# Turning the attention probabilities on VectorE and ScalarE instead of TensorE, in the three later passes

**Profiler page.** How to read it: one execution, slowest core, us unless ns; L and a number is a source line. 1 busy time by engine, 2 the same in 40 slices (tenths; PEclk the granted TensorE clock), 3 DMA queues, 4 the chain that set the end, 5 groups by cost and what they waited for, 6 DMA issues and landing times.

```text
span 1321.2 us, 25070 instructions
## 1 busy us (share of the span) xinstructions
PE 1294.2 (98%) x9792; PEld 1160.1 (88%) x9792; DVE 691.1 (52%) x1213; ACT 556.4 (42%) x1147; POOL 251.1 (19%) x333
## 2 busy tenths in 40 slices
PE   5999999999999999999999999999999999999998
PEld 4898889889988997889889898999999989899997
DVE  7759246824863455755545644543643443434434
ACT  4533333423332436655555545444633333333332
POOL 5412111210221145500000000004920111001110
PEclk9999999999999999999999999999999999999999
DMA  9224302420431149445446434327623553245521
GB/s 314 68 73 126 124 0 72 131 88 1 113 97 44 47 129 317 153 176 184 144 175 207 160 134 179 144 90 275 225 95 145 208 208 124 102 190 208 194 96 47
DMA packets 107533, 185.12 MB, mean 140 GB/s; under 512 B 46433, under 2 KB 54753, under 8 KB 107169
## 3 DMA queue, kind: packets, MB, share of 16 engines
q1 hardware_dynamic: 96624, 148.19, 33.4%
q0 software_dynamic: 10800, 35.40, 7.2%
HBM read 112.77 MB, written 70.78 MB: 139 GB/s over the span
## 4 chain that ended last, share of the span: by engine, by line
PE 92%; DVE 4%; ACT 1%; DMA 1%; issue 1%; POOL 1%; SPq 1%; DVEq 0%; ACTq 0%
PE ps L1212 20%; PE ps L1213 19%; PE ps L1214 19%; PE ps L1394 9%; PE ps L1393 9%; PE ps L1392 9%; PE ps L1254 1%; PE ps L1229 1%; DMA qk_in<-in_qkv 1%; PE ps L1239 1%; PE ps L1383 1%; PE ps L1371 1%; POOL c1w L724 1%; PE ps L1314 1%; PE ps L1313 1%
## 5 line engine op out<-in xcount | busy, mean ns | idle before, releaser
L1392 PE MATMUL ps<-u_items,c1w 128*128 128x256 f32 x848 | 239.8, 283 | 1.2 <-POOL c1w L724 1.2
L1394 PE MATMUL ps<-u_items,c1w 128*128 128x256 f32 x848 | 239.9, 283 | 0.0
L1393 PE MATMUL ps<-u_items,c1w 128*128 128x256 f32 x848 | 239.8, 283 | 0.0
L1212 PE MATMUL ps<-c,hid 128*128 128x512 f32 x576 | 228.8, 397 | 0.0
L1213 PE MATMUL ps<-c,hid 128*128 128x512 f32 x576 | 227.2, 395 | 0.0
L1214 PE MATMUL ps<-c,hid 128*128 128x512 f32 x576 | 224.5, 390 | 0.0
L1147 DVE TENSOR_TENSOR prods<-prods 128x512 f32<-128x512 f32 x72 | 51.8, 720 | 268.7 <-ACT prods L957 268.7
L1392 PEld LDWEIGHTS ps<-u_items,c1w 128*128 128x128 f32 x848 | 161.7, 191 | 11.8 <-POOL c1w L724 1.6
L1393 PEld LDWEIGHTS ps<-u_items,c1w 128*128 128x128 f32 x848 | 161.7, 191 | 9.2
L1394 PEld LDWEIGHTS ps<-u_items,c1w 128*128 128x128 f32 x848 | 161.7, 191 | 0.0
L1214 PEld LDWEIGHTS ps<-c,hid 128*128 128x128 f32 x576 | 108.3, 188 | 24.8
(11 more groups left out here) (145 smaller groups left out, 2787.8 us busy)
## 6 DMA issues: line engine op xcount, KB each, us to landing
items_d<-u_items SPq DMA_DIRECT2D x63, 512.0 KB, 3.5
u_items<-items_d SPq DMA_DIRECT2D x43, 512.0 KB, 9.3
qk_in<-in_qkv SPq DMA_DIRECT2D x36, 512.0 KB, 4.1
late_items<-items_d SPq DMA_DIRECT2D x20, 512.0 KB, 12.6
zx_raw<-x SPq DMA_DIRECT2D x36, 256.0 KB, 3.1
xu<-x SPq DMA_DIRECT2D x36, 256.0 KB, 3.0
u_d<-xu SPq DMA_DIRECT2D x36, 256.0 KB, 3.2
part_d<-o_sb POOLq DMA_DIRECT2D x36, 256.0 KB, 2.7
```

The lines of the kernel that those rows point to most:

```text
L1212: nc.tensor.matmul(outs, lh, rh, start=first, stop=False)
L1392: nc.tensor.matmul(o, hi, u[:, 0, c], start=first and c == 0, stop=False, skip_group_check=True)
L1393: nc.tensor.matmul(o, hi, u[:, 1, c], start=False, stop=False, skip_group_check=True)
L1394: last = nc.tensor.matmul(o, lo, u[:, 0, c], start=False, stop=stop and c == 1, skip_group_check=True)
```

**Starting point.**

| what | value |
|---|---|
| median of 3 runs | 1324.32 us |
| the profiled execution: its time, its span | 1322.88 us, 1321.2 us |
| TensorE products busy | 1294.2 us (98%) |
| VectorE busy | 691.1 us (52%) |
| ScalarE busy | 556.4 us (42%) |
| GpSimd busy | 251.1 us (19%) |
| TensorE's share of the chain that ended last | 92% |
| VectorE's share of that chain | 4% |

**Task.**

```python
# attention: batch 8, heads 8, 576 tokens, head size 64, chunks of 64
scores = scale * np.matmul(q_c, k_c.transpose(0, 1, 2, 4, 3))
scores = scores - np.max(scores, axis=-1, keepdims=True)
attn = np.exp(scores)
attn = attn / (np.sum(attn, axis=-1, keepdims=True) + 1e-09)
out = np.matmul(attn, v_c)
# gated layer: width 512, inner 1024
h = np.maximum(x @ w_in, 0.0)
u, v = (h[..., :d_ff // 2], h[..., d_ff // 2:])
v_n = (v - mu) / np.sqrt(var + 1e-06)
v_s = np.einsum('ts,bsd->btd', w_spatial, v_n) + b_spatial[None, :, None]
x = (u * v_s) @ w_out
# second layer: rank 32, inner 2048
h = xt @ U @ V
u = x + h.transpose(0, 2, 1)
ch = np.maximum(u @ w_ch1, 0.0) @ w_ch2
return (u + ch).astype(np.float32)
```

**Change tried.** In the three later passes (`first` is false) TensorE no longer transposes the probabilities. Right after normalising, VectorE turns every 32x32 block of the 128x512 tile in its place into a new buffer, `blocks`. ScalarE then copies the whole buffer, and copies four quarters of 32 partitions again with the off-diagonal blocks exchanged. The two heads of a slot stand in another order after this, so the values are loaded by four transfers of 64 partitions in place of three, and the products with the values take other slices. The steps of a pass are laid out anew: the groups of attention steps are placed by columns of product work and over the projections `U` too, and the turn of a tile stands in the group with the next tile's scores, one step before its values.

```diff
@@ def attention_groups():
-        groups += [[s for s in tick if s[0] in ("scores", "values", "exp")], [s for s in tick if s[0] in ("normalise", "turn")]]
-    return [g for g in groups if g]
+        groups += [[(s, tick[s]) for s in ("scores", "values", "turn", "exp") if s in tick],
+                   [(s, tick[s]) for s in ("normalise",) if s in tick]]
+    return groups
+
+COLUMNS_OF = {"u": GN * 12, "spatial": HS * (3 * KC + 2), "y": DM * 12, "gate": 0}
+
+def spread_evenly(products, groups):
+    total = sum(COLUMNS_OF[stage] for stage, _ in products)
+    steps, done, n = [], 0, 0
+    for product in products:
+        while n < len(groups) and n * total <= done * len(groups):
+            steps += groups[n]
+            n += 1
+        steps.append(product)
+        done += COLUMNS_OF[product[0]]
+    return steps + [s for g in groups[n:] for s in g]
@@ def pair_steps():
-    return U + spread(SPATIAL + Y, attention_groups()) + v_steps()
+    return spread_evenly(U + SPATIAL + Y, attention_groups()) + v_steps()
@@ SyncE, load_v, later passes
+                    for c in range(2):
+                        for e in range(2):
+                            rows, other = slice(c * CH, (c + 1) * CH), slice(e * CH, (e + 1) * CH)
+                            sp.dma_start(dst[rows, :, e], src[other, :, c]).then_inc(v_landed[t % 3], 16)
@@ ScalarE, turn
-                    nc.scalar.copy(pt_sb[:], ps[:, 6]).then_inc(turn_copied, 1)
+                    if isinstance(m, int):
+                        nc.scalar.copy(pt_sb[:], ps[:, 6]).then_inc(turn_copied, 1)
+                    else:
+                        pt = pt_sb[:].rearrange("p (h e x q) -> p h e x q", h=KC, e=2, x=2)
+                        nc.scalar.copy(pt, blocks[:]).then_inc(turn_based, 1)
+                        act.wait_ge(turn_based, n - T + 1)
+                        for c in range(2):
+                            for x in range(2):
+                                rows = slice(c * CH + x * HB, c * CH + (x + 1) * HB)
+                                other = slice(c * CH + (1 - x) * HB, c * CH + (2 - x) * HB)
+                                last = nc.scalar.copy(pt[rows, :, :, 1 - x], blocks[other, :, :, x])
+                        last.then_inc(turn_copied, 1)
@@ VectorE, normalise
+                    if not first:
+                        dve.wait_ge(probs_done, n + 1)
+                        dve.wait_ge(turn_copied, n)
+                        nc.vector.transpose(blocks[:].rearrange("p h e x q -> p (h e x q)"),
+                                            p_sb[:, t % 2].rearrange("p h e k -> p (h e k)")).then_inc(turn_done, 1)
@@ TensorE
-                first = isinstance(m, int)
+                first = m == 0
-                elif step == "turn":
+                elif step == "turn" and first:
...
+                                half, v_slot, p_slot = (e ^ c, c, c) if first else (c, e, e ^ c)
+                                rows = slice(half * CH, (half + 1) * CH)
+                                last = nc.tensor.matmul(x_ps[out_rows, c, h], v[rows, h, v_slot], pt[rows, h, p_slot],
                                                         start=True, stop=True)
```

More of the change, by code:

```diff
@@ L31 @@
 CH = 64
+HB = CH // 2
 PAIRS = B // 2
@@ L50 @@
 ITEMS = 7
-ARENA = 212000
+ARENA = 212480
 EPS_LN = 1e-6
@@ L71, in attention_groups @@
     for k in range(T + 2):
-        tick = tick_steps(k, True, False)
-        groups += [[s for s in tick if s[0] in ("scores", "values", "exp")], [s for s in tick if s[0] in ("normalise", "turn")]]
-    return [g for g in groups if g]
+        tick = dict(tick_steps(k, True, False))
+        groups += [[(s, tick[s]) for s in ("scores", "values", "turn", "exp") if s in tick],
[12 more added lines that the diff above has]
+    return steps + [s for g in groups[n:] for s in g]
 def with_u(ticks):
@@ L361, in program @@
         pt_sb = put("pt_sb", [P, DM], F32)
+        blocks = put("blocks", [P, KC, 2, 2, HB], F32)
         ident = put("ident", [P, P], F32)
@@ L403, in program @@
         lv_rem = put("lv_rem", [P, 2, P], F32R)
-        lu_raw = put("lu_raw", [P, KC + 1, R], F32)
+        lu_raw = put("lu_raw", [P, KC + 1, R], F32, place["blocks"])
         lv_raw = put("lv_raw", [P, S], F32, place["zx_h"])
@@ L447, in program @@
             scores_done max_done shift_done exp_done sum_done sume_done recip_done probs_done turn_done turn_copied
-            values_done x_hi x_lo
+            turn_based values_done x_hi x_lo
             v_done v_relu v_stat v_aggr v_vare v_rstd v_norm v_hi v_lo u_done u_relu
@@ L473, in program @@
          scores_done, max_done, shift_done, exp_done, sum_done, sume_done, recip_done, probs_done, turn_done, turn_copied,
-         values_done, x_hi, x_lo,
+         turn_based, values_done, x_hi, x_lo,
          v_done, v_relu, v_stat, v_aggr, v_vare, v_rstd, v_norm, v_hi, v_lo, u_done, u_relu,
@@ L503, in load_v @@
                 src = qkv[m, t, :, 2].rearrange("p (h c d) -> p h c d", h=KC, c=2)
[L504 to L508, removed]
+                dst = v_in[:, t % 3].rearrange("p (h x d) -> p h x d", h=KC, x=2)
+                if first:
+                    sp.dma_start(dst[:, :, 0], src[:, :, 0]).then_inc(v_landed[t % 3], 16)
+                    for e in range(2):
+                        rows, other = slice(e * CH, (e + 1) * CH), slice((1 - e) * CH, (2 - e) * CH)
+                        sp.dma_start(dst[rows, :, 1], src[other, :, 1]).then_inc(v_landed[t % 3], 16)
+                else:
+                    for c in range(2):
+                        for e in range(2):
+                            rows, other = slice(c * CH, (c + 1) * CH), slice(e * CH, (e + 1) * CH)
+                            sp.dma_start(dst[rows, :, e], src[other, :, c]).then_inc(v_landed[t % 3], 16)
             load_qk(0, 0)
@@ L1231, in attention @@
                     last.then_inc(scores_done, 1)
-                elif step == "turn":
-                    if first and t == 0:
+                elif step == "turn" and first:
+                    if t == 0:
                         pe.wait_ge(ident_ready, 1)
                     pe.wait_ge(probs_done, n + 1)
-                    if not (first and n == 0):
+                    if n > 0:
                         pe.wait_ge(x_lo, n)
@@ L1242, in attention @@
                 elif step == "values":
-                    pe.wait_ge(v_landed[t % 3], 48 * (3 * m + t // 3 + 1))
+                    pe.wait_ge(v_landed[t % 3], 48 * (t // 3 + 1) if first else 48 * 3 + 64 * (3 * (m - 1) + t // 3 + 1))
                     pe.wait_ge(turn_copied, n + 1)
@@ L1247, in attention @@
                     pe.sem_inc(pe_waited, 1)
-                    v = v_in[:, t % 3].rearrange("p (h c d) -> p h c d", h=KC, c=2)
+                    v = v_in[:, t % 3].rearrange("p (h x d) -> p h x d", h=KC, x=2)
+                    pt = pt_sb[:].rearrange("p (h x q) -> p h x q", h=KC, x=2)
                     for h in range(KC):
@@ L1251, in attention @@
                             for e in range(2):
-                                out_rows, rows = slice(e * CH, (e + 1) * CH), slice((e ^ c) * CH, (e ^ c) * CH + CH)
-                                cols = slice(h * P + c * CH, h * P + (c + 1) * CH)
-                                last = nc.tensor.matmul(x_ps[out_rows, c, h], v[rows, h, c], pt_sb[rows, cols],
+                                out_rows = slice(e * CH, (e + 1) * CH)
+                                half, v_slot, p_slot = (e ^ c, c, c) if first else (c, e, e ^ c)
+                                rows = slice(half * CH, (half + 1) * CH)
+                                last = nc.tensor.matmul(x_ps[out_rows, c, h], v[rows, h, v_slot], pt[rows, h, p_slot],
                                                         start=True, stop=True)
```

**Effect.** The kernel now needs 0.99% less time.

The kernel after takes 1311.43 us (median of 5 runs, 1310.71 to 1312.45) against 1324.32 us before in the same comparison: a ratio of 0.9901, 95% interval 0.9888 to 0.9915, or 12.9 us less. The forecast was 1312 us.

The account below looks back on a forecast made before the run. The prediction took TensorE, busy 98% of the span, to bound the three passes. Removing transposes (9.5 us) and waits (2.7 us) gave 12.2 us together, so it expected 1312 us, between 1305 and 1322.

Parts of the forecast that it names:

- TensorE bounds the passes, and what is taken off it reaches the end: Three passes over the pairs: TensorE busy 98% of the span, so time taken off it shortens the kernel unless another engine limits.
- The four transposes of a tile cost 0.35 us, 9.5 us in all: TensorE, from the transposes' start to the next product's start: 0.35 us removed for each of 27 tiles, 9.5 us.
- A wait of 0.1 us per tile for the copy of the turned tile, 2.7 us in all: Values after scores, waiting for ScalarE to copy the turned tile: estimated 0.1 us for each of 27 tiles, 2.7 us.
- VectorE is the danger: Under the spatial products: 7.3 us of VectorE work per 7.1 us TensorE step for five tiles, given back under the output products.
- ScalarE is mostly waiting, and the values need the result only a step later: ScalarE's one copy of 0.586 us per tile becomes five, at most 2.9 us; no loss was counted for them.
- The strongest way to a slower kernel: Exponentials queue behind ScalarE's five copies, delaying VectorE and TensorE: 27 us lost against 12 won, 1339 us; chance of slower 0.12.

**Why the prediction came out right, and which of its terms were wrong.**

The main cause of the 12.9 us is that TensorE, which bounds the three passes, no longer does the transposes and no longer waits around them, less what ScalarE's small copies make it wait anew. The small copies are the four of 32 partitions that exchange the off-diagonal blocks. The old order lays the attention steps by count between the spatial and the output products; the even order is the new one, which lays them by columns of product work and over the projections too. A pass is cut from the first of the last projections of a pair to the same product of the next pair. By the length of one pass, and three times that:

| kernel | one pass, us | against before, us | in three passes, us |
|---|---|---|---|
| before | 122.93 | | |
| only the even order, TensorE turns | 120.72 | -2.21 | -6.6 |
| only the turn moved, old order | 120.62 | -2.31 | -6.9 |
| the turn moved, old order, no small copies | 120.35 | -2.58 | -7.7 |
| both: the kernel after | 118.86 | -4.07 | -12.2 |
| after without ScalarE's four small copies | 116.60 | -6.33 | -19.0 |
| after with no turn on any engine | 116.52 | -6.41 | -19.2 |

The sum read from it: waits around the turns, taken away by the even order, 6.6 us; the turns themselves, 120.72 - 116.60 = 4.12 us a pass, 12.4 us; given back to the small copies, 118.86 - 116.60 = 2.26 us a pass, 6.8 us. 6.6 + 12.4 - 6.8 = 12.2 us. The prediction summed 9.5 + 2.7 - 0 = 12.2 us. It put the turns 2.9 us and the waits 3.9 us too low, and left out a loss of 6.8 us: the three errors cancel, and that the forecast of 1312 us lies so close to the measured 1311.43 us is luck. (These sums are from one profiled execution of each kernel. That of before took 1322.88 us, under its median of 1324.32 us, so the medians give 0.7 to 1.4 us more for each.) The points are these.

- *TensorE bounds the passes, and what is taken off it reaches the end.* Right, and the strongest support is the kernel without the small copies: TensorE is busy in all of the 116.60 us of its pass, and the kernel takes 1304.62 us.
- *The four transposes of a tile cost 0.35 us, 9.5 us in all.* Undersized. The step that failed was to count from the start of the transposes to the start of the next product. That product is slowed too: the one after it starts 0.22 us later and not the usual 0.13. A turn costs 0.44 us; 27 of them make 11.9 us, and the runs give 12.4 us.
- *A wait of 0.1 us per tile for the copy of the turned tile, 2.7 us in all; otherwise the products follow each other without a gap.* Undersized, and the second half was wrong. Measured from the product ahead of them to the second one behind, less the usual distances, turn, scores and values cost 2.05 us where they stood together, which happened three times a pass; scores with values alone cost 1.29 us and a turn alone 0.44 us, so 0.32 us were waiting each time. (The prediction took the wait as 0.79 - 0.69 us, from the end of the scores; but without a turn ahead of them the values start 0.51 us after the scores, while these still run.) And once a pass a turn waited until VectorE had split the last result: that turn cost 1.82 us, 1.38 us more than the others. In the kernel before, one of the three places, and below it the turn that waited:

```profile
237.25 0.29 PE L1314 MATMUL ps<-ws_l,stack 128*128 128x288 f32 x1
237.39 0.60 PE L1239 MATMUL ps<-ident,p_sb 128*128 128x128 f32 x4
...
239.57 0.29 PE L1213 MATMUL ps<-ws_l,vg_h 128*128 128x288 f32 x1
```
```profile
222.82 0.29 PE L1314 MATMUL ps<-ws_l,stack 128*128 128x288 f32 x1
224.31 0.63 PE L1239 MATMUL ps<-ident,p_sb 128*128 128x128 f32 x4 [1.20 <-DVE xT L1028]
...
224.91 0.29 PE L1213 MATMUL ps<-ws_l,vg_h 128*128 128x288 f32 x1
```

  3 x 0.32 + 1.38 = 2.3 us a pass, and the run with the order alone took away 2.21 us.
- *VectorE is the danger: 7.3 us of its work to a TensorE step of 7.1 us while the spatial products run, a deficit that is given back under the output products.* That it costs nothing in the end was right in the even order, as far as it was tested without the small copies: with VectorE's turn left out there as well, the time stayed at 1304.71 us against 1304.62 us. The deficit itself did not show: in that kernel without the small copies VectorE was busy for 32.75 of the 36.97 us of the spatial products. In the old order, which packs more tiles between the spatial products, VectorE was the limit by its timeline: without the small copies the kernel still took 1315.57 us. The gains of the two parts alone, 7.7 us for the order and 8.0 us for the turn, can't be added: both take away the same waits around the turns, and each order brings new waits of its own, the old one for VectorE and the even one for the small copies. The spatial products of the kernel without the small copies (stretch, its length, then busy time and number of instructions of TensorE, its weight loads, VectorE, ScalarE and GpSimd, the granted clock, the busy share of the transfers, GB/s):

```profile
204.33:241.30 36.97, 36.97 (x549) 35.66 (x549) 32.75 (x56) 13.46 (x26) 9.38 (x7) 1.00 0.35 98
```

- *ScalarE is mostly waiting, and the values need the result only a step later.* This is the step that failed, at 6.8 us. ScalarE works in order, and other things than the values need it: the exponential and the rounding of the gated tile, for both of which VectorE waits. In the kernel after, GpSimd and ScalarE, then VectorE:

```profile
216.93 1.41 POOL L702 TENSOR_TENSOR gt<-gt,uT 128x576 f32<-128x576 f32 x1 [3.07 <-DVE gt L1113]
```
```profile
220.77 1.65 ACT L823 COPY pt_sb<-blocks 32x256 f32<-32x256 f32 x4
222.44 0.63 ACT L808 ACTIVATE p_sb<-p_sb 128x512 f32<-128x512 f32 x1
222.98 0.66 ACT L874 CAST vg_h<-gt 128x576 fp32r<-128x576 f32 x1
```
```profile
220.69 0.69 DVE L1049 TENSOR_TENSOR p_sb<-ps,smax 128x512 f32<-128x512 f32 x1
221.30 0.68 DVE L1069 TENSOR_TENSOR xT<-ps,xT 128x512 fp32r<-128x512 f32 x1
223.67 0.76 DVE L1119 TENSOR_TENSOR vg_l<-gt,vg_h 128x576 fp32r<-128x576 f32 x1 [1.69 <-ACT vg_h L874]
224.35 0.75 DVE L1113 TENSOR_TENSOR gt<-ps,bias 128x576 f32<-128x576 f32 x1
```

  The gated tile is ready at 218.34 and the exponential's input at 221.38, but ScalarE begins the exponential at 222.44, after the copies, and the rounding behind it; VectorE stands idle for 1.69 us, and its bias addition ends at 225.10, just before TensorE's next spatial product can start at 225.15, after a wait of 0.17 us. VectorE then works without a pause until 231.57, idles for 0.67 us once more, and doesn't catch up: two later products wait 0.58 and 0.64 us. Without the small copies the same wait of VectorE is 0.67 us, and TensorE doesn't wait:

```profile
219.79 0.76 DVE L1112 TENSOR_TENSOR vg_l<-gt,vg_h 128x576 fp32r<-128x576 f32 x1 [0.67 <-ACT vg_h L867]
220.46 0.75 DVE L1106 TENSOR_TENSOR gt<-ps,bias 128x576 f32<-128x576 f32 x1
```

  And once a pass the values themselves came too early for the copies:

```profile
261.13 0.69 PE L1297 MATMUL ps<-pt_sb,v_in 64*64 64x64 f32 x32 [0.30 <-ACT pt_sb L823]
```

  Laid product by product beside the kernel without the small copies, this pass falls back at four products alone: by 0.24, 0.85 and 0.85 us at the three that wait for VectorE's bias addition, and by 0.37 us at these values. That is all of the 2.26 us, within rounding.
- *The strongest way to a slower kernel: the exponentials queue behind the copies, VectorE idles about 1 us a tile for them, and TensorE loses all of it, 27 us.* The mechanism is there, but its price was put too high. VectorE's waits for ScalarE's rounding and exponential grew from 4.9 to 9.6 us in the pass of nine tiles, and VectorE had the spare time for over half of that: the pass lost 2.26 us, and the copies cost 6.8 us in all, not 27. These waits in the kernel after and, below, without the small copies (us in total, times, longest):

```profile
DVE vg_l L1119 <- ACT vg_h L874: 6.1, 5, 1.8
DVE ssum L1054 <- ACT p_sb L808: 3.5, 3, 1.7
```
```profile
DVE vg_l L1112 <- ACT vg_h L867: 3.5, 5, 0.8
DVE ssum L1047 <- ACT p_sb L808: 1.4, 2, 0.7
```

Both the rounding of the gated tiles and the exponential have a part in it. How much of the 6.8 us goes through either was not separated: no run moved the copies to another place in ScalarE's order. Nor did a run keep the copies and leave out VectorE's turn, so how much less they would cost beside a less loaded VectorE is open.

**What to carry to other kernels.**

Work moved off the engine that bounds a kernel is paid for in the order of the engines that take it, not in their busy share. Here 43.6 us of small copies on ScalarE, which was busy for less than half of the span, cost 6.8 us: two results that VectorE waited for stood behind them. And 19 us of new work on VectorE, the fuller engine in that stretch, cost nothing once its tiles had been spread and the small copies were left out. So look for what stands behind the new work in its engine's queue, and who waits for that. And take the price of a piece of work on the bounding engine from a product well before it to one well after it, since its neighbours are slowed too.

**What the runs showed of the hardware that was not expected.**

- A copy of 32 partitions by 256 elements on ScalarE takes 0.404 us, and one of 128 by 512 takes 0.622 us. Fewer partitions save nothing that shows (copies of 128 by 256 out of PSUM take 0.373 us in the same kernel); half the elements per partition saves 0.218 us, or 0.85 ns for each of 256. Four such copies, 1.65 us, move half the tile and cost more than twice as much as the copy of the whole of it. The Trainium skill, "ScalarE: Activation LUTs", section "What ACT_TABLE_LOAD costs", gives 0.833 ns per element along a partition and a fixed part of 186 ns for an activation without pointer operands; an estimate from it is 399 and 613 ns, and the two rows agree with 404 and 622 ns.
- The turn in 32x32 blocks takes VectorE 0.711 us for 128x512 float32 elements; the four transposes of the same tile took 0.44 us of TensorE's time. The Trainium skill, "VectorE: DVE Perf Modes", section "The three transpose paths", puts VectorE ahead (311 ns against 390 ns for a 128x128 tile of bf16); here, in float32 and in a row of products, it is the other way round, and the measurement decides. That the turn pays on VectorE fits with TensorE being the bound here.
- A tiny VectorE instruction, the addition of a constant to 128x8 elements, takes 0.17 us or 0.9 us. In the kernel after, GpSimd's multiplication and the two additions nearest to it:

```profile
233.75 1.41 POOL L702 TENSOR_TENSOR gt<-gt,uT 128x576 f32<-128x576 f32 x1 [2.58 <-DVE gt L1113]
```
```profile
234.30 0.89 DVE L1056 TENSOR_SCALAR ssum<-ssum 128x8 f32<-128x8 f32 x1
...
241.01 0.17 DVE L1056 TENSOR_SCALAR ssum<-ssum 128x8 f32<-128x8 f32 x1
```

  The first was issued while GpSimd multiplied, from 233.75 to 235.16, and ends at 235.19; the second met no such work. Of the 27 additions in the three passes, the 12 that were issued during such a multiplication took 0.88 to 0.92 us, the other 15 took 0.17 or 0.18 us. The Trainium skill, "SBUF — State Buffer", section "SBUF: two separate sides", says that a VectorE instruction in a mode with two ports, or with two inputs in SBUF, shares a pair of ports with GpSimd, and that whoever starts first has the pair for its whole instruction while the other is blocked. The rows agree with that, though no row shows in which mode the addition ran. No run here took this overlap away.
